# Wide reciprocal for the output gate, decay by DMA and a reordered front part in an mLSTM and two-layer MLP kernel

**Profiler page.** How to read it: one execution, slowest core, us unless ns; L and a number is a source line. 1 busy time by engine, 2 the same in 40 slices (tenths; PEclk the granted TensorE clock), 3 DMA queues, 4 the chain that set the end, 5 groups by cost and what they waited for, 6 DMA issues and landing times.

```text
span 416.7 us, 10071 instructions
## 1 busy us (share of the span) xinstructions
PE 409.5 (98%) x3901; PEld 388.4 (93%) x3901; DVE 263.3 (63%) x547; ACT 278.0 (67%) x480; POOL 163.3 (39%) x133
## 2 busy tenths in 40 slices
PE   8999999999999999999999999999999999999997
PEld 5798989999999999999999999999989989998896
DVE  6878996686677758647265757666565564455360
ACT  5986547346525624632367698988779778887991
POOL 4468524222321422232159038531551353155243
PEclk9999999999999999999999999999999999999999
DMA  6992600340150029000223210000000000010001
GB/s 213 308 316 95 211 2 3 102 163 0 51 195 15 0 98 305 10 3 2 77 84 120 69 58 2 0 33 2 0 33 0 2 0 2 0 63 2 1 2 63
DMA packets 14867, 28.19 MB, mean 68 GB/s; under 512 B 1584, under 2 KB 7472, under 8 KB 14832
## 3 DMA queue, kind: packets, MB, share of 16 engines
q1 hardware_dynamic: 14444, 26.72, 20.1%
q10 hardware_dynamic: 388, 0.99, 0.8%
HBM read 25.71 MB, written 2.00 MB: 66 GB/s over the span
## 4 chain that ended last, share of the span: by engine, by line
PE 89%; DVE 3%; ACT 3%; issue 2%; POOL 1%; DMA 0%; SPq 0%; ACTq 0%; DVEq 0%; POOLq 0%
PE bank L1226 41%; PE bank L1234 27%; PE bank L1459 10%; PE bank L1163 3%; PE bank L1194 2%; PE bank L1178 2%; POOL act_lo L486 1%; PE bank L1204 1%; PE bank L1210 1%; PE bank L1363 1%; PE bank L1276 1%; DVE act_lo L235 1%; PE bank L1435 1%; ACT soft L687 1%; PE bank L1139 1%
## 5 line engine op out<-in xcount | busy, mean ns | idle before, releaser
L486 POOL TENSOR_TENSOR act_lo<-hid,act_hi 128x512 fp32r<-128x512 f32 x48 | 66.0, 1403 | 96.3 <-ACT act_hi L702 96.3
L1226 PE MATMUL bank<-x_lo,wi_hi 128*128 128x256 f32 x336 | 90.2, 283 | 0.0
L1234 PE MATMUL bank<-wo_hi,act_hi 128*128 128x320 f32 x256 | 79.9, 312 | 1.0 <-DVE act_lo L235 1.0
L1234 PE MATMUL bank<-wo_hi,act_lo 128*128 128x320 f32 x256 | 79.1, 309 | 0.0
L1234 PE MATMUL bank<-wo_lo,act_hi 128*128 128x320 f32 x256 | 79.1, 309 | 0.0
L235 POOL TENSOR_TENSOR act_lo<-act,act_hi 128x512 fp32r<-128x512 f32 x28 | 36.2, 1292 | 104.0 <-ACT act_hi L550 104.0
L1226 PE MATMUL bank<-x_hi,wi_hi 128*128 128x256 f32 x224 | 65.4, 292 | 0.6 <-DVE x_lo L896 0.6
L1226 PEld LDWEIGHTS bank<-x_lo,wi_hi 128*128 128x128 f32 x336 | 64.2, 191 | 0.0
L1226 PE MATMUL bank<-x_hi,wi_lo 128*128 128x256 f32 x224 | 63.3, 283 | 0.0
L902 DVE TENSOR_TENSOR act<-bank,act 128x512 f32<-128x512 f32 x48 | 33.1, 690 | 45.4 <-ACT act L544 45.2
L550 ACT ACTIVATE act_hi<-act 128x512 fp32r<-128x512 f32 x48 | 30.2, 632 | 41.1 <-DVE act L902 41.0
(11 more groups left out here) (151 smaller groups left out, 940.7 us busy)
## 6 DMA issues: line engine op xcount, KB each, us to landing
stage<-w_out SPq DMA_DIRECT2D x8, 640.0 KB, 6.4
decay<-neg_top_rows SPq DMA_DIRECT2D x8, 512.0 KB, 3.7
stage<-w_in SPq DMA_DIRECT2D x6, 512.0 KB, 6.9
ks<-k_t SPq DMA_DIRECT2D x12, 160.0 KB
kt<-k_tok SPq DMA_DIRECT2D x6, 320.0 KB, 5.4
out<-out_sb SPq DMA_DIRECT2D x12, 160.0 KB, 1.9
v<-v_tok SPq DMA_DIRECT2D x5, 328.0 KB, 4.9
qs<-q_t SPq DMA_DIRECT2D x10, 160.0 KB
```

Of the source, the lines that this page charges most:

```text
L486: pool.tensor_tensor(act2_lo[:, half, p, :], hid[:, p, :], act2_hi[:, half, p, :], ALU.subtract).then_inc(low2, 1)
L1226: last = pe.matmul(dst, w, x, start=(n == 0), stop=(n == len(parts) - 1))
L1234: last = pe.matmul(dst[b][:, 0:DM], a[:, t], w[:, j, :], start=(first and n == 0), stop=(last_tile and n == 2))
```

**Timings so far.**

- median of 3 runs: 419.64 us (418.61 to 426.59)
- the profiled execution: 418.45 us, span 416.7 us
- TensorE busy: 409.5 us, 98%
- VectorE busy: 263.3 us, 63%
- ScalarE busy: 278.0 us, 67%
- GpSimd busy: 163.3 us, 39%
- granted TensorE clock: 1.00 throughout
- matmul share of the chain that ended last: 89% (VectorE 3%, ScalarE 3%, issue 2%)

**Computes.**

```python
for t in range(S):
    m_new = np.maximum(f_gate[:, :, t] + m, i_gate[:, :, t])
    f_stab = np.exp(f_gate[:, :, t] + m - m_new)
    i_stab = np.exp(i_gate[:, :, t] - m_new)
    C = f_stab[:, :, None, None] * C + i_stab[:, :, None, None] * einsum('bhd,bhe->bhde', vt, kt)
    n = f_stab[:, :, None] * n + i_stab[:, :, None] * kt
    h_tilde = einsum('bhde,bhe->bhd', C, qt)
    denom = np.maximum(np.abs(einsum('bhd,bhd->bh', n, qt)[:, :, None]), 1.0)
    o = 1.0 / (1.0 + np.exp(-o_gate[:, :, t]))
    y[:, :, t] = o * h_tilde / denom

h = x @ w_in;  x = (h - np.tanh(h)) @ w_out                       # layer one
h = x @ w_in2; out = (h * np.tanh(np.log1p(np.exp(h)))) @ w_out2  # layer two
```

**Patch.** Four things change together.

- `mix`: `og` holds exp(-o) in place of sigmoid(o). The gain is 1 / ((1 + exp(-o)) * den), a reciprocal over 128x320, and y is the sum times the gain. The sum of past and chunk is written back to PSUM. For chunk 0 the last copy of 64 columns goes, since TensorE writes those twice.
- The decay of the state over a chunk (`carry`) reached all partitions by matmuls with a diagonal and two masks, and a copy; now two small DMAs store it to DRAM and two load it back to all partitions.
- The front part: the scores of chunk 0 come ahead of the last spread rows, fillers move, the state is cleared later, the first weight tile is split in halves and its low part is made earlier, and chunk 0 is turned half by half.
- The first tile of layer one starts with the products that need only high parts.

```diff
 def mix(c, b, first):
     dve.wait_ge(sums, 2 * c + b + 1)
-    if first:
-        both = intra0[b][:, 0:HB * E].rearrange("p (h e) -> p h e", h=HB)
-    else:
-        both = mixed[:, :, :]
+    both = (intra0[b] if first else intra)[:, 0:HB * E].rearrange("p (h e) -> p h e", h=HB)
+    if not first:
+        dve.wait_ge(cols_ready, c + 1)
         past = cols[:, 64 + HB * b:64 + HB * (b + 1)].unsqueeze(2).to_broadcast([P, HB, E])
-        link(dve.tensor_tensor(both, inter[...], past, ALU.mult))
+        link(dve.tensor_tensor(mixed[:, :, :], inter[...], past, ALU.mult))
         linked()
-        dve.tensor_tensor(both, intra[...], both, ALU.add).then_inc(sums_read, 1)
+        link(dve.tensor_tensor(both, both, mixed[:, :, :], ALU.add))
...
-    link(dve.tensor_scalar(den[:, :], both[:, :, D], -1.0, None, ALU.mult))
+    link(dve.tensor_scalar(den[:, :], both[:, :, D], -1.0, 1.0, ALU.mult, ALU.max))
     linked()
-    link(dve.scalar_tensor_tensor(den[:, :], den[:, :], 1.0, both[:, :, D], ALU.max, ALU.max))
+    link(dve.tensor_tensor(den[:, :], both[:, :, D], den[:, :], ALU.max))
     linked()
-    link(dve.reciprocal(den[:, :], den[:, :]))
+    dve.wait_ge(gate_open, NB * c + b + 1)
+    link(dve.scalar_tensor_tensor(gain[:, :, :], og[:, HB * b:HB * (b + 1), :], 1.0,
+                                  den[:, :].unsqueeze(2).to_broadcast([P, HB, D]), ALU.add, ALU.mult))
     linked()
-    scaled = dve.tensor_tensor(gain[:, :, :], both[:, :, 0:D], den[...].to_broadcast([P, HB, D]), ALU.mult)
...
-    link(dve.tensor_tensor(y[:, b, 0:DM]..., gain[:, :, :], og[:, HB * b:HB * (b + 1), :], ALU.mult))
+    link(dve.reciprocal(gain[:, :, :], gain[:, :, :]))
+    linked()
...
+    opened = dve.tensor_tensor(y[:, b, 0:DM]..., both[:, :, 0:D], gain[:, :, :], ALU.mult)
+    if first:
+        opened.then_inc(y_ready, 1)
+        return

 def output_gate(c, halves=1):
-        act_.activation(og[:, n, :], og[:, n, :], ACT.Sigmoid)
+        act_.activation(og[:, n, :], og[:, n, :], ACT.Exp, scale=-1.0)

+def store_carry(c, buf=0):
+    sp.wait_ge(gate_rows, c + 1)
+    for odd in range(2):
+        sp.dma_start(carry_rows[odd, :].unsqueeze(1), rows[buf][64 + odd:64 + NH:2, L - 1:L]).then_inc(carry_out, 16)
+def load_carry(c):
+    sp.wait_ge(carry_out, 32 * c)
+    if not isinstance(c, int) or c > 1:
+        sp.wait_ge(state_ready, 2 * c)
+    for odd in range(2):
+        mine = slice(odd * ODD, (odd + 1) * ODD)
+        sp.dma_start(carry[mine, :], carry_rows[odd, :].partition_broadcast(ODD)).then_inc(carry_in, 16)

-def carry_column(c):
-    dve.wait_ge(carry_sum, c)
-    dve.tensor_copy(carry[:, :], inter[:, P:P + HP]).then_inc(carry_ready, 1)
-def spread_carry(c):
-    pe.wait_ge(cols_ready, c + 1)
-    for odd in range(2):
-        mine = slice(ODD - odd * ODD, ODD - odd * ODD + P)
-        last = pe.matmul(inter[:, P:P + HP], sides[0:96, mine], diag[0:96, odd:NH:2],
-                         start=(odd == 0), stop=(odd == 1))
-    last.then_inc(carry_sum, 1)
...
+def first_tile():
+    parts = [(wi1_hi, 0, x_hi), (wi1_hi, 1, x_hi), (wi1_hi, 0, x_lo), (wi1_hi, 1, x_lo), (wi1_hi, 2, x_lo),
+             (wi1_lo, 0, x_hi), (wi1_lo, 1, x_hi), (wi1_lo, 2, x_lo)]
+    pe.wait_ge(y_high, 2)
...
+    for some in (range(0, 2), range(2, 5), range(5, 8)):
+        if 2 in some:
+            pe.wait_ge(x_ready, 2)
+        if 5 in some:
+            wait_split(pe, 0, 0)
+        for half in range(2):
+            for n in some:
+                w, t, x = parts[n]
+                last = pe.matmul(hidden[0][...], w[...], x[:, t, :], ...)
...
 # TensorE, front part
-for q in ORDER:
-    spread_rows(0, q)
-    if q != 1:
-        keep_dense(1)
+spread_rows(0, 1)
+keep_dense(1)
+spread_rows(0, 0)
+scores_of(0, 0, 0, True)
+scores_of(0, 0, 1, True)
+spread_rows(0, 2)
+spread_rows(0, 3)
 pe.wait_ge(a_cols, 1)
 turn_gates(0, True)
-scores_of(0, 0, 0, True)
-scores_of(0, 0, 1, True)
...
 # ScalarE, front part
+gate_exponentials(1, 1)
 output_gate(0, NB)
-split_high(act_, 0)
-gate_exponentials(1, 1)
 act_.wait_ge(c_dve, 1)
 for b in range(NB):
+    split_high(act_, 0, b)
     x_high(y_turned, acc, b, b + 1, y_high)
```

More of the change, by code:

```diff
@@ L97, in build @@
     mixed = place("mixed", [P, HB, E], F32)
-    gain = place("gain", [P, HB, D], F32)
     gi = place("gi", [NH, 2, L], F32)
@@ L106, in build @@
     cols = place("cols", [P, 96], F32)
-    diag = place("diag", [P, NH], F32)
-    sides = place("sides", [P, ODD + P], F32)
+    carry_rows = nc.dram_tensor("carry_rows", (2, HP), F32).ap()
     carry = place("carry", [P, HP], F32)
@@ L111, in build @@
     m_new = place("m_new", [NH, 1], F32)
+    gain = place("gain", [P, HB, D], F32)
     den = place("den", [P, HB], F32)
@@ L162, in s @@
         return sem[name]
-    sides_ready = s("sides_ready")
     c_pool, c_dve = s("constants_pool"), s("constants_dve")
@@ L172, in build @@
     kt_in, v_in, og_in = s("kt_in"), s("v_in"), s("og_in")
-    v_ones = s("v_ones")
+    v_ones, state_clear = s("v_ones"), s("state_clear")
     top_split = s("top_split")
@@ L181, in build @@
     cols_ready = s("cols_ready")
-    carry_sum = s("carry_sum")
-    carry_ready = s("carry_ready")
+    carry_out, carry_in = s("carry_out"), s("carry_in")
     spread = [s("spread_low_heads"), s("spread_high_heads")]
@@ L193, in build @@
     gate_open = s("gate_open")
-    sums_read = s("sums_read")
     y_ready = s("y_ready")
@@ L209, in build @@
     kept = s("kept")
+    first_high = s("first_high")
     w_high, w_low, w_low_pool = s("w_high"), s("w_low"), s("w_low_pool")
@@ L286, in load_weights, with split_high, split_low @@
             eng.dma_start(dst, src).then_inc(signal_of(n), 16)
-    def split_high(eng, n):
+    def split_high(eng, n, half=None):
         eng.wait_ge(signal_of(n), landed[n])
         _, raw, hi, _ = weight_unit(n)
-        eng.activation(hi, raw, ACT.Copy).then_inc(w_high, 1)
-    def split_low(eng, n, halves=(0, 1)):
-        eng.wait_ge(w_high, n + 1)
+        if half is not None:
+            raw, hi = (t[:, :, 256 * half:256 * half + 256] for t in (raw, hi))
+        eng.activation(hi, raw, ACT.Copy).then_inc(first_high if half == 0 else w_high, 1)
+    def split_low(eng, n, halves=(0, 1), whole=True):
+        if whole:
+            eng.wait_ge(w_high, n + 1)
         _, raw, hi, lo = weight_unit(n)
@@ L354, in broadcast @@
                 sp.dma_start(decay[:, n, :], flat[n, :].partition_broadcast(P)).then_inc(spread[half], 16)
+        def store_carry(c, buf=0):
+            sp.wait_ge(gate_rows, c + 1)
+            for odd in range(2):
+                sp.dma_start(carry_rows[odd, :].unsqueeze(1),
+                             rows[buf][64 + odd:64 + NH:2, L - 1:L]).then_inc(carry_out, 16)
+        def load_carry(c):
[5 more added lines that the diff above has]
+                sp.dma_start(carry[mine, :], carry_rows[odd, :].partition_broadcast(ODD)).then_inc(carry_in, 16)
         for dst, src in ((gi, gate_i), (gf, gate_f)):
@@ L369, in _ @@
         loads_tok(1)
-        for n in range(4, 8):
+        for n in range(4, 6):
             load_weights(sp, n)
+        store_carry(1, 1)
+        load_weights(sp, 6)
+        load_carry(1)
+        load_weights(sp, 7)
         for signal in (flat_in, spread[0], spread[1]):
@@ L375, in _ @@
         broadcast(2)
+        store_carry(2)
         loads_qk(2)
         loads_tok(2)
+        load_carry(2)
         with sp.Fori(3, CH) as c:
@@ L382, in _ @@
             broadcast(c)
+            store_carry(c)
             loads_qk(c)
             loads_tok(c)
+            load_carry(c)
         for n in range(8, 10):
@@ L415, in _ @@
         pool.memset(filler[:, :], 1.0).then_inc(filler_ready, 1)
+        pool.wait_ge(filler_ready, 1)
+        pool.memset(qs[32:ODD, :, :], 0.0).then_inc(qs_clear, 1)
+        pool.wait_ge(qs_clear, 1)
         pool.memset(ident[:, :], 0.0).then_inc(pool_link, 1)
@@ L419, in _ @@
         pool.wait_ge(pool_link, 3)
-        pool.memset(qs[32:ODD, :, :], 0.0).then_inc(qs_clear, 1)
-        pool.wait_ge(qs_clear, 1)
         pool.affine_select(out=ident[:, :], in_=ident[:, :], compare_op=ALU.not_equal, fill=1.0, base=0,
@@ L433, in _ @@
         pool.wait_ge(c_pool, 6)
[L434 to L439, removed]
         pool.sem_inc(lows, RING)
@@ L445, in weigh_keys @@
                 pool.memset(v1[:, :, D:E], 1.0).then_inc(v_ones, 1)
+                pool.wait_ge(v_ones, 1)
+                pool.memset(state[:, :, :], 0.0).then_inc(state_clear, 1)
+                pool.wait_ge(state_clear, 1)
             else:
@@ L457, in _ @@
         weigh_keys(0, True)
-        pool.wait_ge(y_ready, 2)
-        split_low(pool, 0)
+        pool.wait_ge(first_high, 1)
+        split_low(pool, 0, (0,), False)
+        split_low(pool, 0, (1,))
         split_low(pool, 2)
@@ L504, in gate_exponentials @@
                             bias=neg_top[buf][:, L - 1:L]).then_inc(act_link, 1)
+            if not isinstance(c, int):
```

(115 more changed lines are left out.)

**Effect.** Change in run time: +4.1%.

The changed kernel took 435.51 us (median of 5, 434.71 to 439.5) against 419.58 us: ratio 1.0407, 95% interval 1.0358 to 1.0455 (ratio and interval leave out the execution of 426.59 us of the kernel before, which is over 1.5% above its fastest). It is slower by 16 us, twice the 8 us that were forecast, and outside the range.

What follows compares the result with a forecast made beforehand. TensorE was taken to bound the kernel from 80 to 118 us, VectorE's chain of waits the front and first group. 419.6 + 3.5 + 3 + 1.5 = 427.6 us; predicted 427 us, range 416 to 433.

Steps and rivals of the forecast that it cites:

- The reciprocal grows with its elements: In each mix, widening 128x8 to 128x320 at 8.6 ns per element gives a 2.9 us reciprocal, about 2.5 us more per mix.
- The front part, +3.5 us: Before layer one: two mixes in series add 5 us, and about 1.5 us is given back.
- the new order: Front part: earlier scores, the dropped copy and diag, and the first tile begun on high parts give back about 1.5 us.
- The first group, +3 us: First layer-one group: two mixes at 2.5 us, half hidden behind the den step's wait and the moved transfers.
- the slow step: First layer-one group: the 1.79 us den step, waiting for GpSimd, whose wait half hides the longer mixes.
- The three later groups, +1.5 us: Later layer-one groups: about 1 us of 2.5 passes VectorE's slack, less the carry matmuls; net +0.5 us each.
- the carry matmuls: Later groups: these matmuls go, which saves 0.51 us of TensorE time per group.
- The way to the other side, 415 us: Reciprocal at fixed latency, about 0.55 us, one chance in four: front gains 2 us, groups 2.5 us, kernel takes 415 us.
- the counter-case: The fixed-latency reciprocal case: mix shorter than before, front gains 2 us, groups 2.5 us; one chance in four.

**Why the prediction was wrong: one wait was moved behind the long instruction.**

The forecast was 427 us, from +3.5 us in the front part, +3 in the first layer-one group and +1.5 in the three later ones; the kernel took 435.5 us, from 419.6.

**The main cause of the outcome.** The mix of past and chunk now holds a reciprocal over 128x320, 2.15 us long, and `turn_gates`, a small transpose that TensorE runs in the middle of four of the five groups that work out a chunk, no longer waits only until VectorE has read the sums, but until y of the second mix is ready:

```diff
 def turn_gates(c, peeled=False):
     pe.wait_ge(gate_rows, c + 1)
     if not peeled:
-        pe.wait_ge(sums_read, 2 * c)
+        pe.wait_ge(y_ready, 2 * c)
```

Together they put the whole 4.9 us mix into TensorE's chain. The trace shows TensorE waiting 10.4 us in four such waits, where before the change it had none, and after some of them it runs below its full clock. With only the early release put back, the kernel took 425.8 us; with only the narrow reciprocal and the Sigmoid put back, 425.6 us; with both put back, 417.3 us, faster than before the change by 2 us. So 18 us are lost by the two together. The three later groups show best that it is the pair: against 36.1 us a group with both put back, the late release alone costs 0.5 us, the wide reciprocal alone 1.0, and the two together 3.4.

Outside those groups the wide reciprocal is not cheap by itself. With the early release kept it costs 8.6 us (425.8 against 417.3), and as the only edit to the kernel before 12.6 us (431.9 against 419.3), of which 9.8 of 13.0 us in the profiles lie in the front and the first group. What the late release costs beside a narrow reciprocal is less certain: of the 7.4 us between the profile of that kernel and that with both put back, 2.3 are in the first group and 1.4 in the later ones, and 3.7 are in the front, where the granted clock read 0.50 for 9 us and no wait of TensorE on y shows.

**The reciprocal grows with its elements: right in kind, a third too large.** The prediction took the excess of the 8-element reciprocal over a one-element copy as a price per element and came to 2.9 us, with one chance in four for a fixed latency of 0.55 us. Measured were 2.15 us, that is (2153 - 203) / 312 = 6.25 ns for each further element. The Trainium skill (VectorE: DVE Perf Modes, "First, the fixed hardware budget") says that the reciprocal runs as an iterative divide with a repeat count of 8, on a pipe where an addition needs one of the eight stages. The trace agrees in kind, since the 320-element product beside it takes 491 ns, less than a quarter of the reciprocal.

**The front part, +3.5 us: right in size, partly by luck.** With the clock at full speed in the front, in a kernel with more fillers ahead of the turns of y, the first projection starts at 21.8 us against 18.8 before: +3.0. In the profiled execution of the change itself it started at 27.3 us, with matmuls as long as at the lower clock. The forecast was 5 us for two longer mixes less 1.5 us for the new order. Both terms were too large: with the narrow reciprocal and the early release put back the first projection starts at 19.3 us, so the longer mixes cost 2.5 us there and the new order gave back nothing at this mark. With the narrow reciprocal in the front alone it started at 19.5 us, and the kernel took 431.6 us.

**The first group, +3 us: right in size, not in mechanism.** It takes 47.2 us against 43.6, +3.6. The prediction had two longer mixes on VectorE, half hidden behind a 1.79 us step that waits for GpSimd. They are there, with 45.7 us once the early release is put back. But 1.5 us of the 3.6 go with the wait ahead of the transpose, 3.9 us long here, which the prediction did not name; that group began at a lower clock, so at full clock the share may be larger. And the slow step did not go: it came back as a `gain` step of 2.03 us in the second mix.

**The three later groups, +1.5 us: this step failed.** The prediction looked only at what VectorE does behind the mix, the residues, the low parts and the input of the next group, found 1.8 us of slack, let 1 us of 2.5 through and took 0.5 off for the carry matmuls, the small products that spread the state's decay. That part of the argument held: with the early release put back the groups take 37.1 us against 36.55, +0.5 each, as forecast; and the wide reciprocal alone in the kernel before makes them 37.6, +1.0 each. What it missed stands in the code: the semaphore that counted the reading of the sums is gone, and every TensorE wait on it in the groups became a wait on y; of these only the one of `turn_gates` shows in the list of waits. The groups took 40.0, 38.5 and 40.1 us, +9 us in all, in place of +1.5. This term is 7.5 us of the miss of 8.

**The clock, not in the forecast.** The wait itself is 2.1 to 2.2 us in each of the later groups. The groups of 40 us and that of 38.5 differ by what follows: 12 matmuls that take 1.80 us at full clock took 2.39, and 16 that take 1.92 took 2.84. The granted clock read 0.69 in the 5.5 us behind the wait of one group and 1.00 in another with a wait of the same length. The chain and the stretch behind that one (columns: start, us, what; then stretch, us, PE, PEld, DVE, ACT, POOL busy, PEclk, DMA share, GB/s):

```profile
137.76 1.80 PE bank L1250 x12
139.56 1.92 PE bank L1242 x16
```

```profile
137.50:143.00 5.50, 5.50 (x41) 5.50 (x42) 4.24 (x9) 1.28 (x3) 1.29 (x1) 1.00 0.84 282
```

A price of 1.5 us thus came on top of 2.1 us, in two groups of three. The Trainium skill (TensorE: Matmul & The Clock Gate, "What's actually happening") says that the clock is gated to half, 1.2 GHz, when the engine has been idle; these rows agree, with a clock that fell after idle time of 2.1 us, but not each time.

**The way to the other side, 415 us.** It needed a reciprocal of fixed latency, with a chance of one in four; the latency was not fixed. The half a us per group that the prediction gave the carry matmuls came true: with both causes undone the groups take 36.1 us against 36.55. The 2 us that the counter-case gave the front did not, even with a short reciprocal: the first projection starts at 19.3 us, no earlier than the 18.8 of before, and that kernel takes 417.3 us.

**What to carry to other kernels.**

When a diff replaces one semaphore by a later one, list every engine that waited on the old one and lay the longest instruction between the two signals on each of those paths; the slack behind the changed code says nothing on them. A reciprocal is not a cheap elementwise step: take it on the narrow operand and multiply. When TensorE is the bound, a wait costs its length and possibly the matmuls behind it at half clock, so release it at the last read that it truly depends on.

**What the runs showed of the hardware.**

- VectorE's reciprocal costs 6.25 ns per element and lane beyond the first 8 (203 ns for 128x8, 2153 ns for 128x320), while a two-operand product of 320 elements takes 491 ns.
- The same 2.1 us of idle TensorE was followed by a clock of 0.69 over the next 5.5 us in some groups and by 1.00 in another; which ones differs between kernels (two of the three later groups of the changed kernel, one of three with the narrow reciprocal in the front). In the front, after 2.1 us of idle between 14 and 17 us, the kernel with the early release had 0.60 from 17 to 20 us and 0.50 from 20 to 23 us.
- In the profiled execution of the change, the granted clock reads 1.00 in the front, yet its filler matmuls take longer than in the kernel with more fillers. The timeline lines of the two, in that order:

```profile
14.94 0.61 PE L1398 MATMUL bank<-filler 128*128 128x512 bf16 x1
```

```profile
11.26 0.39 PE L1398 MATMUL bank<-filler 128*128 128x512 bf16 x1
14.24 2.33 PE L1398 MATMUL bank<-filler 128*128 128x512 bf16 x10
```

In the chain, where only the time to the next instruction counts, the first has 0.54 us. Fillers of the kernel with the narrow reciprocal put back have the same 0.54 us in a stretch whose clock reads 0.50; ten in a row in the kernel with more fillers take 2.33 us. So the clock column alone can mislead at the start of a span; the durations of equal matmuls are the check. That this front ran at the lower clock is an inference from them, and what kept it there was not settled.
- The second mix of the first group has its `gain` step of two SBUF operands at 2.03 us, against 0.49 us in most others. GpSimd worked on subtractions from 50.3 to 53.9 us, and the step ran from 52.2 to 54.3 us; in the kernel before, the 1.78 us `den` step ended at 36.9 us and GpSimd's subtraction at 36.8 us. That the two hinder each other was not tried by a run here.
